# The head of a fused attention, mixer and routed-expert kernel in another order

### What is the reference?

```python
q_s = exp(q - max(q, axis=-1)); q_s /= sum(q_s, axis=-1) + 1e-9
k_s = exp(k - max(k, axis=2));  k_s /= sum(k_s, axis=2) + 1e-9
kv  = einsum('bhsd,bhse->bhde', k_s, v)           # 4 batches, 8 heads, 576 tokens, 64
x   = einsum('bhsd,bhde->bhse', q_s, kv)          # then as (4, 576, 512)
h = relu(x^T @ w_tok1) @ w_tok2;  u = x + h^T     # w_tok1 576x256, w_tok2 256x576
x = u + relu(u @ w_ch1) @ w_ch2                   # w_ch1 512x1536, w_ch2 1536x512
logits = x @ w_gate                               # and a local gate: keep the expert of the token before
out = p[e] * (relu(x @ w1[e]) @ w2[e])            # one of 8 experts, 512x1024 and 1024x512
```

### What does the change do?

- POOL builds the constants of the routing (before_b, behind, below, the iotas) after its share of both groups' queries and of the weight splits, no longer first. The fills of the value tiles come after the signal that releases PE, and PE's first key-value product waits for them by a signal of their own.
- For groups 0 and 1 each half of the queries has its own sum, reciprocal and scaling on DVE and POOL; before, both halves had to be summed first. Their place in DVE's list is another: group 0's first sum is taken ahead of the key maxima; group 1's key maxima come ahead of its query maxima, and its query sums behind group 0's key-value scaling.
- PE has 70, 8, 4 and 8 `keep_warm` products where it had 96, 4, 32 and 8, and takes "qT23" of group 0 later and "h1" of group 0 earlier.
- ACT copies group 0's mix before it rounds the second token weight, and makes the high parts of the channel weights later: the second half of w_ch1 behind group 1's h1, the four pieces of w_ch2 between the u tiles and behind the first two chunks. DVE makes its low parts of w_ch2 behind the u tiles and behind the first three chunks.

```diff
--- before.py
+++ after.py
@@ -515,7 +515,7 @@
             def kv(n, g):
 
                 if n == 0:
-                    pe.wait_ge(consts, 2)
+                    pe.wait_ge(padded, 3)
                 pe.wait_ge(kexp_done, 2 * n + 2)
                 pe.wait_ge(v_in[g], 16 * (HG + 1) * ((n - g) // NG + 1))
                 for c in range(CG):
@@ -706,14 +706,14 @@
             pe.sem_inc(x1r_ready, 1)
             pe.wait_ge(consts, 1)
 
-            keep_warm(96)
+            keep_warm(70)
             steps(("mT", 0))
+            keep_warm(8)
+            steps(("ksub", 0))
             keep_warm(4)
-            steps(("ksub", 0))
-            keep_warm(32)
-            steps(("qT01", 0), ("qT23", 0))
+            steps(("qT01", 0))
             keep_warm(8)
-            steps(("kv", 0), ("mT", 1), ("ksub", 1), ("mix", 0), ("kv", 1), ("qT01", 1), ("h1", 0), ("mix", 1), ("qT23", 1), ("h1", 1))
+            steps(("kv", 0), ("mT", 1), ("qT23", 0), ("ksub", 1), ("mix", 0), ("kv", 1), ("h1", 0), ("qT01", 1), ("mix", 1), ("qT23", 1), ("h1", 1))
             for j in range(2 * KD):
                 u_tile(0, j)
             for idx in range(HEAD):
@@ -988,6 +988,7 @@
 
             steps(0, "qexp", "qexp2", "kexp", "kexp2", "qT01", "qT23")
             steps(1, "qexp", "qexp2", "kexp", "kexp2")
+            steps(0, "mix")
             act.wait_ge(wt2_in, 16)
 
             for m in range(KT):
@@ -995,20 +996,19 @@
                 act.activation(halves[:, :, 0:2 * P], wt2_raw[:, m, 0:FULL].rearrange("p (h s) -> p h s", h=2), ACT.Copy)
                 last = act.activation(halves[:, :, 2 * P:HS], wt2_raw[:, m, FULL:S].rearrange("p (h s) -> p h s", h=2), ACT.Copy)
             last.then_inc(wt2_ready, 1)
-            steps(0, "mix")
+            steps(0, "h1")
+            steps(1, "qT01")
             split_first(0, 1)
-            steps(1, "qT01")
-            steps(0, "h1")
+            steps(1, "mix", "qT23", "h1")
             split_first(2, 3)
-            split_second(0)
-            steps(1, "mix", "qT23", "h1")
-            split_second(1)
             for j in range(2 * KD):
                 u_out(0, 0, j, first=True)
-                if j in (1, 3):
-                    split_second(2 + j // 2)
+                if j in (2, 5):
+                    split_second(j // 3)
             for idx in range(HEAD):
                 chunk_out(0, idx)
+                if idx < 2:
+                    split_second(2 + idx)
             batch(0, True, True)
             for b in range(1, LAST):
                 batch(b, True, True)
@@ -1137,16 +1137,30 @@
                     dve.wait_ge(padded, 1)
                 dve.tensor_reduce(qmax[g][:, IHALF[part], :], loaded(n, qraw, qb)[:, IHALF[part], :, :], AX_X, ALU.max).then_inc(qmax_done, 1)
 
+            def qsum_of(n, g, part):
+
+                dve.wait_ge(qexp_done, 2 * n + part + 1)
+                return dve.tensor_reduce(qsum[g][:, IHALF[part], :], by_head(queries(n))[:, IHALF[part], :, :], AX_X, ALU.add)
+
+            def qden_of(g, these, steps_before):
+                dve.wait_ge(qrec_step, steps_before + 1)
+                dve.tensor_scalar(qden[g][:, these, :], qsum[g][:, these, :], 1e-9, None, ALU.add).then_inc(qrec_step, 1)
+                dve.wait_ge(qrec_step, steps_before + 2)
+                dve.reciprocal(qrec[g][:, these, :], qden[g][:, these, :]).then_inc(qrec_step, 1)
+
             def qrec_of(n, g, part):
-                dve.wait_ge(qexp_done, 2 * n + part + 1)
-                done = dve.tensor_reduce(qsum[g][:, IHALF[part], :], by_head(queries(n))[:, IHALF[part], :, :], AX_X, ALU.add)
-                if part == 0:
-                    return
-                done.then_inc(qrec_step, 1)
-                dve.wait_ge(qrec_step, 3 * n + 1)
-                dve.tensor_scalar(qden[g][:, :, :], qsum[g][:, :, :], 1e-9, None, ALU.add).then_inc(qrec_step, 1)
-                dve.wait_ge(qrec_step, 3 * n + 2)
-                dve.reciprocal(qrec[g][:, :, :], qden[g][:, :, :]).then_inc(qrec_step, 1)
+
+                done = qsum_of(n, g, part)
+                if part == 1:
+                    done.then_inc(qrec_step, 1)
+                    qden_of(g, slice(0, NI), 3 * (n + NG))
+
+            def first_qsum(n, part):
+                qsum_of(n, n, part).then_inc(qrec_step, 1)
+
+            def first_qrec(n, part):
+
+                qden_of(n, IHALF[part], 3 * (2 * n + part))
 
             def u_out(bn, j):
 
@@ -1427,19 +1441,28 @@
                 lo, raw, hi = (x[:, j * CPIECE:(j + 1) * CPIECE, :].rearrange("p c n -> p (c n)") for x in (wc2[1], wc2_raw, wc2[0]))
                 dve.tensor_tensor(lo, raw, hi, ALU.subtract).then_inc(wc2_lo, 1)
 
-            steps(0, "qmax", "qmax2", "kmax", "kmax2", "mT", "qrec", "qrec2", "ksub", "ksub2")
-            steps(1, "qmax", "qmax2", "kmax", "kmax2", "mT", "ksub", "ksub2", "qrec", "qrec2")
+            steps(0, "qmax", "qmax2")
+            first_qsum(0, 0)
+            steps(0, "kmax", "kmax2")
+            first_qrec(0, 0)
+            steps(0, "mT")
+            first_qsum(0, 1)
+            first_qrec(0, 1)
+            steps(0, "ksub", "ksub2")
+            steps(1, "kmax", "kmax2", "qmax", "qmax2", "mT", "ksub", "ksub2")
             steps(0, "kv")
+            for part in range(2):
+                first_qsum(1, part)
+                first_qrec(1, part)
             steps(1, "kv")
             split_first(0)
             split_first(2)
-            split_second(0)
             for j in range(2 * KD):
                 u_out(0, j)
-                if j == 2:
-                    split_second(2)
+            split_second(0)
             for idx in range(HEAD):
                 chunk_out(0, idx)
+            split_second(2)
             batch(0, True, True)
             for b in range(1, LAST):
                 batch(b, True, True)
@@ -1650,13 +1673,45 @@
             make(pool.affine_select(out=ident[:, :], in_=ident[:, :], compare_op=ALU.not_equal, fill=1.0, base=0,
                                     pattern=[[-1, P]], channel_multiplier=1))
             make(pool.memset(ones_b[:, :], 1.0))
-            for x in vb:
-                make(pool.memset(x[:, :, :, DH:DH + 1], 1.0))
             pool.memset(kvd[:, :, :, :], 0.0).then_inc(consts, 1)
             pool.wait_ge(consts, 1)
             for x in vb:
+                make(pool.memset(x[:, :, :, DH:DH + 1], 1.0))
                 make(pool.memset(x[REST:P, :, TOP, :], 0.0))
-            make(pool.memset(wt1[REST:P, TOP, :], 0.0))
+            pool.memset(wt1[REST:P, TOP, :], 0.0).then_inc(padded, 1)
+            pool.wait_ge(padded, 3)
+
+            def scaled(n, part, x, by, op, signal):
+                pool.tensor_tensor(by_head(queries(n))[:, IHALF[part], :, :], x[:, IHALF[part], :, :],
+                                   by[:, IHALF[part], :].unsqueeze(3).broadcast_to([P, IHALF[part].stop - IHALF[part].start, HG, DH]), op).then_inc(signal, 1)
+
+            def pool_sub(n):
+                for part in range(2):
+                    pool.wait_ge(qmax_done, 2 * n + part + 1)
+                    scaled(n, part, loaded(n, qraw, qb), qmax[n % NG], ALU.subtract, qsub_done)
+
+            def pool_scale(n):
+                if not early(n):
+                    pool.wait_ge(qrec_step, 3 * (n + NG) + 3)
+                for part in range(2):
+                    if early(n):
+                        pool.wait_ge(qrec_step, 3 * (2 * n + part) + 3)
+                    scaled(n, part, by_head(queries(n)), qrec[n % NG], ALU.mult, qn_done)
+
+            def softmax_steps(n):
+                pool_sub(n)
+                pool_scale(n)
+
+            for n in range(NG):
+                softmax_steps(n)
...
             make(pool.affine_select(out=before_b[:, :], in_=ones_b[:, :], compare_op=ALU.is_gt, fill=0.0, base=0,
                                     pattern=[[1, P]], channel_multiplier=-1))
             make(pool.affine_select(out=behind[:, :], in_=ones_b[:, :], compare_op=ALU.is_gt, fill=0.0, base=0,
@@ -1679,34 +1734,6 @@
             last.then_inc(consts, 1)
             pool.wait_ge(consts, 2)
 
...
             for n in range(NG, NG * B):
                 softmax_steps(n)
```

More of the change, by code:

```diff
@@ L1657, in _ @@
             for x in vb:
+                make(pool.memset(x[:, :, :, DH:DH + 1], 1.0))
                 make(pool.memset(x[REST:P, :, TOP, :], 0.0))
-            make(pool.memset(wt1[REST:P, TOP, :], 0.0))
+            pool.memset(wt1[REST:P, TOP, :], 0.0).then_inc(padded, 1)
[19 more added lines that the diff above has]
+                softmax_steps(n)
+            for j in (1, 3):
+                for part in (slice(0, CH // 2), slice(CH // 2, CH)):
+                    pool.wait_ge(wc1_hi, j + 1)
+                    pool.tensor_tensor(wc1[1][:, j, part], wc1_raw[:, j, part], wc1[0][:, j, part], ALU.subtract).then_inc(wc1_lo_pool, 1)
+            for j in (1, 3):
+                for c in range(j * CPIECE, (j + 1) * CPIECE):
```

(2 more changed lines are left out.)

### What did one profiled run look like?

One profiled execution on the slowest core, in us unless ns is written; L12 is line 12 of the kernel. 1 busy time (PEld: TensorE's weight loads), 2 busy tenths in 40 slices (PEclk: granted clock), 3 DMA queues, 4 the chain that ended last, 5 costly groups with the idle time before them and its releaser, 6 DMA issues.

```text
span 749.0 us, 13880 instructions
## 1 busy us (share of the span) xinstructions
PE 734.3 (98%) x4756; PEld 671.6 (90%) x4757; DVE 299.7 (40%) x620; ACT 230.4 (31%) x435; POOL 142.3 (19%) x165
## 2 busy tenths in 40 slices
PE   6999999999999999999999999999999999999997
PEld 6879999999999999999999999988888888888885
DVE  5646241226241226241223643486624462222531
ACT  2754133114133113223113025222624552222531
POOL 6572020002020002020000015012312231111221
PEclk9999999999999999999999999999999999999999
DMA  9940314001304001400001240113822662111000
GB/s 222 380 86 22 74 30 98 1 2 45 83 20 110 0 1 36 93 6 27 1 1 38 95 145 32 49 32 126 334 98 87 201 219 89 50 38 41 30 24 12
DMA packets 71995, 57.62 MB, mean 77 GB/s; under 512 B 54892, under 2 KB 57228, under 8 KB 71952
## 3 DMA queue, kind: packets, MB, share of 16 engines
q1 hardware_dynamic: 68432, 47.58, 21.3%
q0 software_dynamic: 3520, 9.44, 3.7%
HBM read 48.79 MB, written 10.31 MB: 79 GB/s over the span
## 4 chain that ended last, share of the span: by engine, by line
PE 95%; ACT 2%; DVE 1%; POOL 1%; DMA 1%; issue 0%; POOLq 0%; DVEq 0%
PE bank L610 41%; PE bank L737 16%; PE bank L762 15%; PE bank L552 4%; PE bank L581 4%; PE bank L749 2%; PE bank L620 2%; PE bank L523 2%; PE bank L575 2%; PE bank L631 2%; PE bank L685 1%; PE bank L497 1%; PE bank L540 1%; PE bank L562 1%; ACT wc_h L972 1%; DMA xg<-x_rows,id_in 1%
## 5 line engine op out<-in xcount | busy, mean ns | idle before, releaser
L610 PE MATMUL bank<-u_h,wc_h 128*128 128x288 f32 x384 | 119.6, 312 | 0.0
L610 PE MATMUL bank<-hid_h,wc_h 128*128 128x288 f32 x384 | 117.1, 305 | 0.0
L610 PE MATMUL bank<-hid_l,wc_h 128*128 128x288 f32 x384 | 113.3, 295 | 0.0
L610 PE MATMUL bank<-u_l,wc_h 128*128 128x288 f32 x384 | 113.2, 295 | 0.0
L610 PE MATMUL bank<-hid_h,wc_l 128*128 128x288 f32 x384 | 113.1, 295 | 0.0
L610 PE MATMUL bank<-u_h,wc_l 128*128 128x288 f32 x384 | 113.1, 295 | 0.0
L737 PE MATMUL bank<-wslots,xgT_h 128*128 (+1 forms) x344 | 110.6, 402 | 0.0
L762 PE MATMUL bank<-wslots,hT_h 128*128 (+1 forms) x336 | 103.9, 390 | 0.0
L1386 DVE SCALAR_TENSOR_TENSOR hid_l<-bank,hid_h 128x288 fp32r<-128x288 f32 x96 | 43.4, 455 | 125.4 <-ACT hid_h L929 124.9
L929 ACT ACTIVATE hid_h<-bank 128x288 fp32r<-128x288 f32 x96 | 39.2, 409 | 117.4 <-PE bank L610 117.4
L762 PEld LDWEIGHTS bank<-wslots,hT_h 128*128 128x128 f32 x336 | 62.9, 188 | 13.0
(11 more groups left out here) (261 smaller groups left out, 1059.0 us busy)
## 6 DMA issues: line engine op xcount, KB each, us to landing
w1raw<-in_moe_w_dram SPq DMA_DIRECT2D x20, 512.0 KB, 5.6
w2raw<-in_moe_w_dram SPq DMA_DIRECT2D x20, 512.0 KB, 4.9
wc_raw<-in_moe_w_ch_dram SPq DMA_DIRECT2D x8, 768.0 KB, 11.4
x_rows<-x1n SPq DMA_DIRECT2D x16, 256.0 KB, 2.2
kb<-in_k_dram SPq DMA_DIRECT2D x24, 128.0 KB, 2.9
qb<-in_q_dram SPq DMA_DIRECT2D x24, 128.0 KB, 2.9
vb_e<-in_v_dram SPq DMA_DIRECT2D x16, 128.0 KB, 3.1
vb_o<-in_v_dram SPq DMA_DIRECT2D x16, 128.0 KB, 3.0
```

The costliest lines, as they stand in the source:

```text
L610: last = pe.matmul(to, lhsT, rhs, start=(m == 0), stop=(m == len(mms) - 1))
```

### What were the times without the change?

| What | Value |
|---|---|
| time, median of 3 (lowest to highest) | 750.92 us (750.43 to 751.5) |
| profiled execution: time, span | 750.76 us, 749.0 us |
| PE busy | 734.3 us (98%) |
| DVE, ACT, POOL busy | 299.7, 230.4, 142.3 us |
| span until the first chunk's product | 51.79 us |
| of the first 52.16 us PE is busy | 43.11 us |
| of the first 52.16 us DVE, ACT, POOL are busy | 30.94, 28.59, 37.28 us |
| from 52.16 to 70 us PE is busy | 17.84 of 17.84 us |
| granted clock of PE in all these stretches | 1.00 |

### What happened to the run time?

Change in run time: -0.23%.

| | Before | Changed |
|---|---|---|
| median of 20 executions each | 750.93 us (750.31 to 752.55) | 749.4 us (747.36 to 751.49) |
| ratio, 95% interval | | 0.9977 (0.9968 to 0.9986) |
| profiled execution: time, span | 750.76, 749.0 us | 750.29, 748.6 us |
| first chunk's product starts | 51.79 us | 49.51 us |

The account below looks back on a forecast made before the run. The prediction took the kernel as bound by PE (98% busy) except in its head. A head gain of 3.8 us less 1.6 us given back made 2.2 us: 748.7 us, range 746.6 to 750.4.

Parts of the forecast that it names:

- what the head gains: From the start to the first chunk: chunk starts at about 48.0 us instead of 51.79, a gain of 3.8 us.
- The early chain: Head: POOL's subtraction starts at about 6.0 us, key maxima end near 10.2 instead of 12.1, key differences start 2.3 us earlier.
- The first key-value product: PE's head: it waits for its exponentials or values and starts at about 15.2 us instead of 19.74, 4.5 us earlier.
- the 26 fewer keep-warm products only follow this: PE's head: the 26 fewer filler products only follow the earlier start of the first key-value product; no size given.
- The first u tile and the first chunk: End of the head: first u tile from 38.63 to about 34.7 us, first chunk at about 48.0 instead of 51.79.
- What is given back: First and third chunks: DVE's low parts at the evictions make PE stand some 0.8 us each, 1.6 us together.
- The rival: Behind the projections: moved splits hold up accumulators for their whole length, 6.7 us against 3.8 gained, 753.8 us; slower chance 0.07.

Follow-up runs that it names:

- the run with two waits filled: Changed kernel with 28 products between group 0's first query transposes' halves and 28 instead of 8 before the first key-value product: 749.23 us, ratio 0.9973.
- both runs with filled waits: Changed kernel with 28 products in each of two later waits: 749.23 us; the other also had 96 instead of 70 first products: 750.58 us.

### Why was the prediction right in its direction and near in its size, and wrong in steps on the way?

The prediction was 748.7 us (746.6 to 750.4), faster; measured were 749.4 us against 750.93, ratio 0.9977 (0.9968 to 0.9986), a gain of 1.5 us where 2.2 were forecast. It was right in its sum more than in its steps, and in part by luck: what the head gains with the clock held (4.7 us in the run with two waits filled, put at 3.8) and what is given back behind it (2.6, put at 1.6) were both put about 1 us too small, which cancels, and a fall of the clock was not in the sum.

**The main cause of the outcome.** PE's first key-value product starts earlier, at 16.91 us instead of 19.74 (16.08 when profiled again), and the head is shorter for it. Most of that is PE's order: before, the product's inputs were ready at 17.36 us, and it stood another 2.4 us behind the transposes of the rest of the queries and 8 products that nothing reads; in the changed kernel these transposes stand behind it. Part of the gain is lost to a lower clock during that product, and 2.6 us are given back behind the head.

Neither the moved splits nor the moved constants gain at the median by themselves. With the splits put back where they were and the rest changed, the time is 749.41 us against 751.52 on the same chip, ratio 0.9967 (0.9954 to 0.9979); with the splits alone moved it is 753.28 us, ratio 1.0025 (1.0014 to 1.0036); with the constants alone moved 751.29 us against 750.82, ratio 0.9996 (0.9987 to 1.0005). Yet in the profiled execution of that last kernel the product's inputs were ready at 16.23 us, 1.1 earlier than before, and it started at 19.32, behind the same transposes. At like mean clock its executions are 0.6 and 0.9 us faster than those of the kernel before, but 8 of 11 had a mean clock of 0.997 or less. So the freed POOL is worth something, and the clock takes it back. What is left, by subtraction, is DVE's order with the halved query sums and PE's order, on top of the freed POOL. Neither of these was run alone: that PE's order carries most is read from the traces, not shown by a run.

**The early chain: right in kind, with an error of 0.3 to 0.8 us.** The prediction had POOL free at about 6.0 us, the key maxima done at 10.2 instead of 12.1 because they no longer run beside POOL, and the key differences starting 2.3 us earlier. The trace shows POOL's first subtraction at 6.76 us, the maxima done at 10.7, and the key differences at 12.89 us instead of 14.90, which is 2.0 earlier. The queries' transfer landed later in this execution (the query maxima started at 5.92 us instead of 5.35), which explains most of the shift. The two maxima steps shrank from 1.47 and 1.58 us to 0.68 and 0.42. By the Trainium skill ("SBUF — State Buffer", section "Who interferes with whom"), a VectorE instruction with two inputs in SBUF contends with a GpSimd instruction that reads SBUF, and a reduction or one with a single SBUF input does not. The traces agree: the query maxima, a reduction, took 1.5 us with POOL beside them or not, and the key differences, with one input in PSUM, took 1.49 us beside POOL's scaling both before and after.

**The first key-value product: start missed by 1.7 us.** It was put at about 15.2 us and came at 16.91 (16.08 when the kernel was profiled again), held for 1.34 us by the transfer of the values, whose last part was issued at 11.75 us. The prediction had named that wait and put its end too early.

**The step that failed: "the 26 fewer keep-warm products only follow this".** In all, PE has 90 such products where it had 140, and waits took their place. From 13 to 17 us PE was busy for 1.1 us, the granted clock fell to 0.50 from 17 to 19 us, and the product took 4.02 us instead of 2.46. With 28 products in each of the two later waits the clock stayed at 1.00, the product took 2.45 us, no execution of 11 had a mean clock under 0.998, and their spread was 1.3 us instead of 4.1. The median, 749.23 us against 750.82 (ratio 0.9973, 0.9964 to 0.9982), can't be told from that of the changed kernel; in the profiled execution the 28 products themselves kept the product back by about 1 us. What the fall costs is seen in the changed kernel's own executions: the six of 20 with a mean clock of at least 0.999 took 748.2 us at the median, the 12 with 0.997 or less 750.3 us. The kernel before has such executions too, 19 of 47 with 0.997 or less, and they are 1.5 to 1.6 us longer than the others. So what the sum lacked is not the whole of the 2 us, but that the fall comes more often: in 12 of 20 executions instead of 4 in 10. The Trainium skill ("TensorE: Matmul & The Clock Gate", section "What's actually happening") states that the gate has two levels and that the default one is the throttled one, released by activity. The rows show just the two, 0.50 and 1.00, with mixed stretches between.

**The first u tile and the first chunk.** The first u tile was put at 34.7 us and came at 36.51, the first chunk at 48.0 and came at 49.5; profiled again, at 35.65 and 48.6. In both the clock had fallen. With the two later waits filled they came at 34.09 and 47.1. From the start of the first key-value product to the first chunk the prediction had 32.8 us. With the clock fallen the changed kernel took 32.6 us, with the clock held, in both runs with filled waits, 31.0. So the prediction put the product 1.7 us too early and the stretch behind it 1.8 us too long, and that surplus was as large as the cost of the clock that it didn't know of. That is luck.

**What is given back: the size too small, the place half wrong.** The prediction had 1.6 us, as two waits of 0.8 for DVE's low parts at the chunk evictions. From the first chunk to the first router product all five profiled executions with late splits take 56.3 us and the three with early ones 53.6 or 53.7: 2.6 us are given back. Laid product by product beside the kernel before, with 403 products in each, PE loses 0.66 us at the third chunk, 0.19 at the second low part, and 1.76 at a place where the prediction had not looked, the transposes of the next batch's key maxima and the product behind them. (The brackets of the profile show 0.39 and 1.36 of this, as they count from the end of the product before.) Two things made those maxima late. DVE made a low part right ahead of them, and POOL's late low parts stretched them to 1.41 and 1.38 us, from 0.68 and 0.42 before. That is the same contention that the change had just taken out of the head.

**The rival,** that the splits hold up the accumulators for their whole length and the kernel ends at 753.8 us, asked for 2.9 us more than before. Moved alone, the splits cost 1.8 us (753.28 against 751.52): they shortened the second part of the head by 1.0 us and gave back 2.6. In the new head they pay for themselves: put back, they made PE wait 2.30 us for ACT's copy of group 1's mix, where that wait was 0.99 us before, and the second part of the head took 31.09 us instead of 28.74.

**How the sum came out.** The terms add up in each trace. In the profiled execution of the changed kernel the transposes behind the first key-value product came 1.3 us earlier, the rest of the head took 1.0 less, and 2.6 were given back, so that it reached the router products 0.3 us later than before. With the two waits filled, in an execution whose queries landed 0.5 us earlier, the first term was 3.7 us, and 3.7 + 1.0 - 2.6 = 2.1 us is about what that execution's span showed (746.9 us against 749.0). The profile of the kernel before, though, is of an execution with the clock held. Compared at like mean clock, the changed kernel gains 1.9 to 2.8 us: 748.2 and 748.4 us against 750.7 and 750.9 at 0.999 or more, 750.3 and 749.6 us against 752.2 and 752.5 at 0.997 or less (the first time of each pair is from the 20 executions of the first comparison, set against executions of the kernel before on other occasions; the second rests on two executions). That is about the 2.2 us of the forecast; the median shows 1.5 because more of the changed kernel's executions are of the slower kind. What stays unexplained is a scatter behind the head: from the first router product to the end the eight profiled executions took between 642.8 and 644.4 us, with equal work.

### What carries over to other kernels?

- Work moved off a critical stretch lands somewhere. Look at what every engine's list has next at the new place, and at whether two engines that slow each other now meet there; here a 1.8 us low part on DVE and POOL's low parts together cost PE 1.76 us at one place behind the head.
- When waits shrink on one engine and its filler is taken out, check the granted clock in the stretch that follows, and look at more than one execution. Filler inside the waits held the clock here, but where the awaited data came early it kept the next product back by about 1 us.
- When medians lie 1 or 2 us apart, compare executions of like mean clock as well. Here the two kinds lie 1.5 us apart in the kernel before and 2.1 us in the changed one, as much as the medians differ by or more.
- A part of a change may do nothing alone and be needed for the rest: with PE's order and the joint scaling kept, the earlier POOL brought the key maxima's transposes forward by 1.2 us and the first key-value product by only 0.4 us. Look for what stands ahead of a product in its engine's list, though its inputs are ready.

### What did the runs show of the hardware?

- The same first 70 products took 5.41, 5.82, 6.60 and 6.84 us in four executions, from 3.62 or 3.63 us on. In the shortest PE's records go from 12 or 13 per us to 17 in the stretch from 6 to 7 us and 22 in the next; in the two longest they stay at 12 or 13 up to 9 us. That this is the moment at which the clock first rises is likely but not shown: the rows give a granted clock of 1.00 throughout.
- A fall of the clock in the head shows in the time of the whole: mean clocks of 0.997 and less went with times about 1.5 us longer in the kernel before, too (12 executions at 0.999 or more: median 750.7 us; 8 at 0.997 or less: 752.2 us, on one chip; 750.9 and 752.5 us with 9 and 11 executions on another). No profile of such an execution of the kernel before was taken, so where its clock fell isn't known.
- Products with 288 columns that nothing holds up start 0.13 us apart and are recorded as 0.29 us long, so the idle time in the brackets is less than what a wait costs: at the transposes of the key maxima 1.36 us in the brackets, 1.53 us from start to start.
